# Routing spread over eight steps a group, a first tile inside attention, and rows stored by expert

## The edit

- The groups of routing end at blocks 7, 13, 21, 27 and 32 instead of 8, 15, 21, 27 and 32. The work of a group is cut into more pieces, one a step: an argmax over three steps, the ranks and positions over two, the choice of the expert over two; the last arithmetic on the first tiles' token numbers moves from VectorE to GpSimd. The ranks of the fourth group move behind attention.
- In attention's last step TensorE transposes the first tile before the last product with V, and makes the first half of the tile's first products between that product and the transposes of x.
- `xT_lo` of tile 2 is made before the second half of the tables.
- A tile's results go with a plain store to `y_rows`, at a start from a new table, so that an expert's rows follow each other without holes; the token numbers go beside them to `tok_rows`. The dense stage takes its rows in this order, and its results are scattered to `out` by indirect stores that GpSimd issues (24 of 128 rows).
- The first four blocks of rows of the dense stage are loaded while the last expert tiles run, and transposed before and between the halves of the last tile's second product. The 35 filling products on `win_hi` are dropped. The loads of `w_out` follow the loads of those rows.

```diff
 WARM_ROWS = (28, 7)
-GROUPS = ((0, 8), (8, 15), (15, 21), (21, 27), (27, NB))
+GROUPS = ((0, 7), (7, 13), (13, 21), (21, 27), (27, NB))
...
-PREPARE, W1_LOADS, W2_LOADS = 5, (20, 21, 22, 23), (25, 26, 27, 28)
-SPLIT_STEPS = ((23, 25), (28, 30))
+PREPARE, W1_LOADS, W2_LOADS = 5, (21, 22, 23, 24), (25, 26, 27, 28)
+SPLIT_STEPS = ((24, 26), (28, 30))
...
-    y_rows = nc.dram_tensor("y_rows", [N, D], F32).ap()
+    y_rows = nc.dram_tensor("y_rows", [N + P, D], F32).ap()
+    tok_rows = nc.dram_tensor("tok_rows", [N + P, 1], I32).ap()
...
     def x2T_bank(n, t):
-        return DH_ + t % 2 if isinstance(n, int) and 2 <= n < TG else DT + t % 2
+        return CH + t % 2 if isinstance(n, int) and 2 <= n < TG else DT + t % 2
...
         sp.wait_ge(h_done, tiles * 2)
         settle(sp)
-        for j in range(2):
-            load_wout(j)
-
-        sp.wait_ge(y_done, tiles + 1)
-        settle(sp)
...
-        sp.wait_ge(y_stored, tiles * 16)
+        sp.wait_ge(y_stored, last_tile(sp, 1) * 32)
         settle(sp)
...
         load_x2_pair(0, range(TG))
+        for j in range(2):
+            load_wout(j)
+        sp.dma_start(win_tail_raw[:, :, :], w_in.rearrange("(c p) f -> p c f", p=P)[:, :, WA:D2]).then_inc(win_tail_in, 16)
+        sp.wait_ge(y_done, tiles + 1)
+        settle(sp)
         for j in range(2, 4):
             load_wout(j)
-        sp.dma_start(win_tail_raw[:, :, :], w_in.rearrange("(c p) f -> p c f", p=P)[:, :, WA:D2]).then_inc(win_tail_in, 16)
+        sp.wait_ge(y_stored, tiles * 32)
+        settle(sp)
         load_x2_pair(1, range(2))
...
+        for n in range(N // P):
+            sp.dma_start(out_tok[:, n:n + 1], tok_rows[n * P:(n + 1) * P, :]).then_inc(tok_in, 16)
         with sp.Fori(0, NG - 2) as g:
             load_x2_pair(g + 1, range(2, TG))
             load_x2_pair(g + 2, range(2))
-            for t in range(TG):
-                store_out(g, t)
...
+        def soon_rows():
+
+            pool.wait_ge(soon_out, 1)
+            link(G_.tensor_scalar(soon_sum[:, 0:SOON], soon_raw[:, 0:SOON], float(TOK_BASE), None, ALU.mult))
+            link(G_.tensor_tensor(soon_sum[:, 0:SOON], soon_sum[:, 0:SOON], soon_raw[:, SOON:], ALU.add))
+            link(G_.tensor_scalar(soon_sum[:, SOON:], soon_sum[:, 0:SOON], 0.0, float(SKIP + 1), ALU.is_equal, ALU.mult))
+            link(G_.tensor_tensor(soon_sum[:, 0:SOON], soon_sum[:, 0:SOON], soon_sum[:, SOON:], ALU.add))
+            link(G_.tensor_scalar(soon_sum[:, 0:SOON], soon_sum[:, 0:SOON], -1.0, None, ALU.add))
+            G_.tensor_copy(idx[:, 0:SOON], soon_sum[:, 0:SOON]).then_inc(tables_done, 1)
+            pool.wait_ge(tables_done, 1)
+
...
-                if n == GROUPS[g][1] + 5:
+                if n == GROUPS[g][1] + 7:
...
-        def scatter(u):
+        def store_y(u):
             if not isinstance(u, int) or u >= 1:
-                pool.wait_ge(y_stored, 16 * u)
+                pool.wait_ge(y_stored, 32 * u)
                 settle(pool)
             nc.gpsimd.tensor_copy(sidx[:, :], idx[:, bass.ds(u, 1)]).then_inc(sidx_done, 1)
+            if isinstance(u, int) and u == 0:
+                pool.wait_ge(start_tab_done, 1)
+            at = pool.value_load(start_tab[0:1, bass.ds(u, 1)], min_val=0, max_val=N)
             pool.wait_ge(sidx_done, u + 1)
+            settle(pool)
+            pool.dma_start(tok_rows[bass.ds(at, P), :], sidx[:, :]).then_inc(y_stored, 16)
             pool.wait_ge(y_out, u + 1)
             settle(pool)
-            pool.indirect_dma_start(y_rows, bass.IndirectOffsetOnAxis(sidx[:, 0:1], 0), y_sb[:, :], None,
-                                    bounds_check=N - 1, oob_is_err=False).then_inc(y_stored, 16)
+            pool.dma_start(y_rows[bass.ds(at, P), :], y_sb[:, :]).then_inc(y_stored, 16)
 
         def fetch_gates(u):
             nc.gpsimd.tensor_copy(tidx[:, :], idx[:, bass.ds(u, 1)]).then_inc(tidx_done, 1)
...
-        split_wout(0)
-        scatter(last_u)
-        for f in range(1, ahead):
+        store_y(last_u)
+        pool.wait_ge(y_done, tiles + 1)
+        settle(pool)
+        for f in range(ahead):
             split_wout(f)
...
+        pool.wait_ge(tok_in, 16 * (N // P))
+        for g in range(NG):
+            for t in range(TG):
+                pool.wait_ge(*row_out(g, t))
+                pool.indirect_dma_start(out, bass.IndirectOffsetOnAxis(out_tok[:, g * TG + t:g * TG + t + 1], 0), out_sb[:, t, :], None,
+                                        bounds_check=N - 1, oob_is_err=False).then_inc(out_stored[t], 16)
+            for t in range(TG):
+                pool.wait_ge(out_stored[t], 16 * (g + 1))
+            pool.sem_inc(out_free, 1)
...
-        act.wait_ge(y_done, tiles + 1)
-        act.wait_ge(y_stored, tiles * 16)
-        settle(act)
...
-            V.tensor_tensor(first[:, lo:hi, :], lg[:, lo:hi, :], over_e(lmax[:, lo:hi], hi - lo), ALU.is_equal).then_inc(max_found, 1)
-            dve.wait_ge(max_found, g + 1)
+
+        def all_maximal(g):
+
+            lo, hi = GROUPS[g]
+            link(V.tensor_tensor(first[:, lo:hi, :], lg[:, lo:hi, :], over_e(lmax[:, lo:hi], hi - lo), ALU.is_equal))
+            link(V.tensor_tensor(first[:, lo:hi, :], first[:, lo:hi, :], over_i(const("e_minus8", QB), hi - lo), ALU.mult))
 
         def first_maximal(g):
 
             lo, hi = GROUPS[g]
-            link(V.tensor_tensor(first[:, lo:hi, :], first[:, lo:hi, :], over_i(const("e_minus8", QB), hi - lo), ALU.mult))
             link(V.tensor_reduce(emin[:, lo:hi], first[:, lo:hi, :], AX.X, ALU.min))
...
-        def positions(g):
+        def own_ranks(g):
 
             lo, hi = GROUPS[g]
             dve.wait_ge(rank_out, g + 1)
             link(V.tensor_tensor(rank[:, lo + g:hi + g, :], rank[:, lo + g:hi + g, :], onehot[:, lo:hi, :], ALU.mult))
+
+        def positions(g):
+
+            lo, hi = GROUPS[g]
             V.tensor_reduce(pos[:, lo:hi], rank[:, lo + g:hi + g, :], AX.X, ALU.add).then_inc(pos_done, 1)
 
-        def first_expert():
+        def most_chosen():
 
             so_far = rank[:, SURE + CHOICE, :]
             dve.wait_ge(rank_out, CHOICE + 1)
             link(V.tensor_reduce(most[:, :], so_far, AX.X, ALU.max))
             link(V.tensor_scalar(estar_e[:, :], so_far, most[:, 0:1], None, ALU.is_equal))
             link(V.tensor_tensor(estar_e[:, :], estar_e[:, :], const("e_minus8", QB), ALU.mult))
+
+        def choose_expert():
+
             link(V.tensor_reduce(estar[:, :], estar_e[:, :], AX.X, ALU.min))
             V.tensor_scalar(estar_tab[:, :], estar[0:1, :], float(E), None, ALU.add).then_inc(estar_done, 1)
 
         def soon_rows():
 
             dve.wait_ge(sorted_done, 1)
-            link(V.tensor_scalar(soon_sum[:, 0:SOON], ps[:, PL, SOON_AT:SOON_AT + SOON], float(TOK_BASE), None, ALU.mult))
-            link(V.tensor_tensor(soon_sum[:, 0:SOON], soon_sum[:, 0:SOON], ps[:, PL, SOON_AT + SOON:SOON_AT + 2 * SOON], ALU.add))
-            link(V.tensor_scalar(soon_sum[:, SOON:], soon_sum[:, 0:SOON], 0.0, float(SKIP + 1), ALU.is_equal, ALU.mult))
-            V.scalar_tensor_tensor(idx[:, 0:SOON], soon_sum[:, 0:SOON], -1.0, soon_sum[:, SOON:], ALU.add, ALU.add).then_inc(tables_done, 1)
+            V.tensor_copy(soon_raw[:, :], ps[:, PL, SOON_AT:SOON_AT + 2 * SOON]).then_inc(soon_out, 1)
 
...
+            if n == NB - 1:
+                xT_lo_evac(0)
...
                 if after == 2:
+                    all_maximal(g)
+                if after == 3:
                     first_maximal(g)
-                if after == 3:
+                if after == 4:
                     count(g)
-                if after == 4:
+                if after == 5:
                     ranks(g)
+                    own_ranks(g)
+                if after == 6:
                     positions(g)
-                if after == 5 and g == CHOICE:
-                    first_expert()
+                if after == 7 and g == CHOICE:
+                    most_chosen()
+                if after == 8 and g == CHOICE:
+                    choose_expert()
             if n == SORT_STEP + 1:
                 soon_rows()
             if is_block(n + 2):
...
-        xT_lo_evac(0)
+        ranks(IN_A - 1)
+        own_ranks(IN_A - 1)
+        positions(IN_A - 1)
         logits(IN_A)
         maximal(IN_A)
+        all_maximal(IN_A)
         first_maximal(IN_A)
...
+        V.scalar_tensor_tensor(hole[:, :], ntile[0:1, :], float(P), cnt[0:1, :], ALU.mult, ALU.subtract)
...
+        own_ranks(IN_A)
...
+        xT_lo_evac(2)
...
+        shape = [1, TCOLS, E]
+        link(V.tensor_tensor(order_tri[:, :, :], at_order[:, :, :], by_e(hole[:, :]), ALU.mult))
+        V.tensor_scalar(bumped_f[:, :], const("iota_tile", 1), float(SOON), bump[:, 0:1], ALU.is_ge, ALU.mult)
+        link(V.tensor_reduce(hole_q[:, :], order_tri[:, :, :], AX.X, ALU.add))
+        link(V.tensor_tensor(cmp_u[:, :, :], row(tend[0:1, :], shape, False), row(const("iota_tile", 1), shape, True), ALU.is_le))
```

(130 more changed lines are left out.)

14 lines of the change are left out of this document (5 added, 9 removed).

## What the kernel has to compute

```python
# attention: 4 batches, 8 heads, 768 positions, head size 64; chunk 32, left 16, right 8, 8 memory keys
scores = scale * q_c @ concat(mem_k, k_ctx).T
a = exp(scores - max); a /= sum(a) + 1e-9
x[chunk] = a @ concat(mem_v, v_ctx)              # x: 3072 tokens x 512

# experts: 8, hidden size 1024
logits = x @ w_gate + modality_bias[modality_id]
e_idx = argmax(logits, axis=1)                   # first maximum
gate_w = softmax(logits)[arange(N), e_idx]
for e in range(8):
    mask = e_idx == e
    y[mask] = gate_w[mask, None] * (relu(x[mask] @ w1[e]) @ w2[e])

# dense: 512 -> 2048 -> 512
h = y @ w_in
P = a[0] + a[1]*h + a[2]*h**2 + a[3]*h**3
Q = 1 + |b[0]|*|h| + |b[1]|*h**2
out = (P / (Q + 1e-6)) @ w_out
```

## The kernel as it stood

| stretch of the span, us | what runs | TensorE busy | VectorE busy | ScalarE busy | granted clock |
|---|---|---|---|---|---|
| 16 to 56 | attention, hardly any routing | 39.93 of 40 | 34.09 | 34.08 | 1.00 |
| 56 to 154 | attention with routing | 93.74 of 98 | 87.84 | 80.47 | 1.00 |
| 158 to 180 | first products of the experts | 21.58 of 22 | 14.97 | 4.88 | 0.84 |
| 180 to 210 | tables made, experts' tiles | 24.91 of 30 | 16.32 | 8.80 | 0.89 |
| 180 to 471 | experts' tiles | 285.92 of 291 | 91.59 | 86.02 | 0.99 |
| 495 to 505.8 | from experts to the dense stage | 8.85 of 10.8 | 1.61 | 1.68 | 1.00 |
| 535 to 620 | dense stage | 84.05 of 85 | 81.40 | 57.48 | 1.00 |
| 620 to 1048 | dense stage | 423.54 of 428 | 370.23 | 288.71 | 1.00 |

### Profiler output for the unedited kernel

How to read it: one execution, slowest core, us unless ns; L and a number is a source line. 1 busy time by engine, 2 the same in 40 slices (tenths; PEclk the granted TensorE clock), 3 DMA queues, 4 the chain that set the end, 5 groups by cost and what they waited for, 6 DMA issues and landing times.

```text
span 1047.7 us, 19418 instructions
## 1 busy us (share of the span) xinstructions
PE 1022.5 (98%) x5787; PEld 855.5 (82%) x5788; DVE 720.7 (69%) x1177; ACT 587.0 (56%) x1111; POOL 229.9 (22%) x351
## 2 busy tenths in 40 slices
PE   8999999899999999998899999999999999999998
PEld 5989887688888888887678888888888888888886
DVE  5889977532222422233599989888888988988886
ACT  5888872332222522232576676676667667667664
POOL 4454793133322233223245100000000000000000
PEclk9999998899999999999999999999999999999999
DMA  7787861511114211233410020011002001000101
GB/s 233 255 259 238 274 207 29 191 50 40 42 40 164 68 47 43 85 145 99 162 41 2 1 70 10 0 50 30 0 0 75 5 0 60 0 0 0 41 1 41
DMA packets 36635, 81.08 MB, mean 77 GB/s; under 512 B 6286, under 2 KB 7022, under 8 KB 36592
## 3 DMA queue, kind: packets, MB, share of 16 engines
q1 hardware_dynamic: 30496, 64.26, 18.5%
q0 software_dynamic: 6096, 16.27, 4.9%
HBM read 62.41 MB, written 19.41 MB: 78 GB/s over the span
## 4 chain that ended last, share of the span: by engine, by line
PE 87%; DVE 7%; issue 2%; ACT 1%; DMA 1%; DVEq 0%; SPq 0%; POOLq 0%; POOL 0%; ACTq 0%
PE ps L1652 8%; PE ps L1654 8%; PE ps L1653 8%; PE ps L1638 8%; PE ps L1640 8%; PE ps L1639 8%; PE ps L1525 4%; PE ps L1527 4%; PE ps L1526 4%; PE ps L1548 4%; PE ps L1550 4%; PE ps L1549 4%; PE ps L1419 3%; PE ps L1535 2%; PE ps L1398 1%
## 5 line engine op out<-in xcount | busy, mean ns | idle before, releaser
L1652 PE MATMUL ps<-wout_hi,gT_hi 128*128 128x512 f32 x384 | 151.4, 394 | 2.1 <-DVE gT_lo L1321 2.1
L1654 PE MATMUL ps<-wout_hi,gT_lo 128*128 128x512 f32 x384 | 149.7, 390 | 0.0
L1653 PE MATMUL ps<-wout_lo,gT_hi 128*128 128x512 f32 x384 | 149.6, 389 | 0.0
L940 ACT ACTIVATE den<-ps 128x512 f32<-128x512 f32 x96 | 57.4, 598 | 158.9 <-PE ps L1640 158.9
L1638 PE MATMUL ps<-x2T_hi,win_hi 128*128 (+1 forms) x336 | 130.9, 390 | 0.9 <-DVE num L1300 0.9
L1640 PE MATMUL ps<-x2T_hi,win_lo 128*128 (+1 forms) x336 | 130.8, 389 | 0.0
L1639 PE MATMUL ps<-x2T_lo,win_hi 128*128 (+1 forms) x336 | 130.7, 389 | 0.0
L1294 DVE TENSOR_TENSOR num<-num,ps 128x512 f32<-128x512 f32 x96 | 65.9, 686 | 44.2 <-ACT num L941 44.0
L1104 DVE TENSOR_TENSOR xT_lo<-ps,xT_hi 128x512 fp32r<-128x512 f32 x27 | 18.7, 691 | 110.0 <-ACT xT_hi L854 108.4
L898 ACT ACTIVATE h_sb<-ps 128x512 f32<-128x512 f32 x52 | 31.0, 597 | 110.6 <-PE ps L1527 105.4
L840 ACT ACTIVATE probs<-masked,negmax 96x128 f32<-96x128 f32 x256 | 80.2, 393 | 17.7 <-DVE negmax L1018 17.0
(11 more groups left out here) (217 smaller groups left out, 2230.9 us busy)
## 6 DMA issues: line engine op xcount, KB each, us to landing
w_raw<-moe_w SPq DMA_DIRECT2D x32, 512.0 KB, 5.9
qk_in<-qk SPq DMA_DIRECT2D x32, 448.0 KB, 5.6
v_in<-v SPq DMA_DIRECT2D x32, 260.0 KB, 4.6
x_rows<-x_sb SPq DMA_DIRECT2D x32, 192.0 KB, 2.7
out<-out_sb SPq DMA_DIRECT2D x24, 256.0 KB, 2.1
x_raw<-y_rows SPq DMA_DIRECT2D x22, 256.0 KB, 2.7
wout_raw<-moe_w_out SPq DMA_DIRECT2D x4, 1024.0 KB, 7.9
win_raw<-moe_w_in POOLq DMA_DIRECT2D x16, 224.0 KB, 5.0
```

The lines of the kernel that those rows point to most:

```text
L1652: mm(bank, gT_hi[:, gs, tok], wout_hi[:, f, :], start=f == 0, stop=False, skip_group_check=True)
L1653: mm(bank, gT_hi[:, gs, tok], wout_lo[:, f, :], start=False, stop=False, skip_group_check=True)
L1654: last = mm(bank, gT_lo[:, gs, tok], wout_hi[:, f, :], start=False, stop=f == FD - 1, skip_group_check=True)
```

## Forecast, written ahead of the run

TensorE's own work was taken to set the time nearly everywhere, with gains only where it waits or fills in. Terms -11, -3, -1.5, -3 and +1.5 gave -17, less 1 for disturbed gates: -16, so 1034 us, range 1025 to 1042.

## On the chip

Run time went up by 1.2%.

The changed kernel took 1062.47 us (median of 4 runs, 1060.37 to 1066.22) where the kernel before took 1049.87 us beside it: 1.0124 times as long, with a 95% interval of 1.0106 to 1.0141. The forecast was 1034 us, faster. In a later set, beside the kernel before at 1050.78 us, the same unedited kernel took 1077.92 us: 1.0253 times, 1.0225 to 1.0281. The kernel is slower in both; by how much differs between sets, and the experiments come back to that.

What follows compares the result with a forecast made beforehand.

Steps and rivals of the forecast that it cites:

- From experts to the dense stage: Between last expert product and first dense product: loading rows ahead leaves about 2 of 13.1 us, a gain of 11 us.
- gates that come late: At the last expert tiles: earlier row loads may delay the last gates, up to 3 us; 1 us taken in the sum.
- The stores among the tiles: At the expert tiles: two stores a tile from GpSimd instead of one, taken as hidden, with no term in the sum.
- The rival: Two stores lengthen GpSimd's chain past TensorE's tile: 1.5 us on each of 24 tiles, 36 us, 1070 us; slower 0.04.
- Attention: In attention's blocks, where routing on VectorE costs 8.0 us: cutting routing finer gives 3 us back.
- The last step: In attention's last step: the first products placed inside it fill another 1.5 us of TensorE's waiting.
- Tables: Before the third tile: its low part comes earlier, so 3 us of TensorE's 4.6 us wait behind the tables is gained.
- The clock: In attention's last step: the half-speed clock stays, 2.08 us for a product with V that takes 1.42.
- End: After the last row copy: indirect stores issued one by one by GpSimd cost 1.5 us more than direct ones.

## Afterwards

### Why the prediction was wrong

**The main cause** of the slower kernel is the storing of each tile's token numbers, 26 small stores of 512 bytes, together with the indirect stores of the results that these numbers serve. In one set of runs the changed kernel took 1077.9 us, the kernel before 1050.8, and the changed kernel without both 1045.3. In another set the kernel with the token stores left out took 1058.5 us (the kernel before 1050.0), and two that kept them, one with plain stores of the results and one with the first tile back behind attention, took 1073.8 and 1073.9. A tile's 512 bytes go in 16 pieces of 32; at most tiles the last of them arrived 6 to 10 us after issue, and the 256 KB of results behind them only after that, where without the token stores they landed 2.3 us after issue. Transfers on the other queue were held up too: 210 of SyncE's packets took over 0.9 us in the first profile of the changed kernel, against 39 before and 41 without the token stores. Why such small stores arrive so slowly is open.

**The step that failed** first of all: the forecast took the two stores a tile, where there had been one, as hidden, and put nothing for their landing into its sum. The first product with w_out started at 534.5 us in the first profile of the changed kernel and at 521.3 us without the token stores: 13.1 us for them up to there.

That is not the whole miss. The forecast of 16 us gained stands against 16.8 us lost in the profile. Of these 32.8 us, 15.1 lie before the third tile (7.5 forecast as gained, 7.6 lost), 6.1 among the tiles, 6.8 in the change of stages (10 forecast as gained, 3.2 found) and 4.8 at the end (1.5 forecast as lost, 6.3 found).

Point by point:

- **From experts to the dense stage** (forecast: 11 us gained by loading the first rows during the last tiles, less 1 for gates that come late). The mechanism was right. Without the token stores the time from the last tile's transposes of h to the first dense product fell from 24.0 to 12.3 us, a gain of 11.7. With them it was 20.2 us: the rows to be loaded early were stored late, and TensorE waited 6.8 us for them. The step that failed is that loading early makes the rows early; the loads wait for the tiles' stores, and how long those take was never put into the sum.
- **The stores among the tiles** (forecast: hidden; as a rival, 1.5 us more on each of 24 tiles, 1070 us, with the chance of slower at 0.04). The rival named the right place, GpSimd's chain, but its chance was far too small, and that its 1070 us lies between the 1062 and 1078 us measured is luck. It was priced as 36 us, the same delay on every tile; in the first profile the tiles together lost 6.1 us. Of this 5.2 are one tile that took 17.45 us where others take 12.29, and it went with the token stores; 0.9 stayed without them. The issue of a token store was 0.58 us; the landing was the cost.
- **Attention** (forecast: 3 us from finer routing). At most half of it came: from the first to the 31st product with V the kernel took 131.2 us instead of 132.8, but the same attention took from 131.0 to 132.7 us in the profiles of the other kernels, so even 1.5 us is not shown. The sum of VectorE's work is the same and the engine is nearly full.
- **The last step** (forecast: 1.5 us by filling a wait with the first tile's transposes and half of its first products). No gain is seen. The last product with V started at 154.1 us in both kernels, and took 2.5 us against 2.1. With the last rank products behind both halves of the first tile, instead of between them, VectorE's tables began 2.8 us later, and TensorE, its products already made, stood idle 3.2 us for them. With the first tile put back behind attention that idle time went, but in the kernel without token stores and with plain outputs the median changed by 0.65 us only, which is within the spread. The step that failed is that moving work earlier on TensorE shortens the chain; it moved the work on which VectorE's chain hangs behind it.
- **Tables** (forecast: 3 us gained, as 4.6 us of waiting for the third tile's low part goes). The low part did come in time, but TensorE still stood idle for 3.2 us at the same place: its own sequencer reads table entries there, and in the kernel before it did so inside the 4.6 us. So about 1.4 us could be gained (4.6 less 3.2), not 3. And GpSimd was made to wait for the new table of starts before its next gather, which does not need the table; the gather was issued at 198.7 us (185.3 in the kernel before), landed 5.5 us later, and TensorE waited 3.2 us for it. Issuing it before the wait gave 7.6 us (1044.7 to 1037.1 us, both without token stores and with plain outputs). The prediction had counted the longer table on VectorE's side alone.
- **The clock.** The prediction let it be except in the last step. Between 150 and 215 us the granted clock was 0.87 before and 0.79 in the first profile of the changed kernel. There it fell from 2.4 to 1.2 GHz behind such idle times (TensorE was idle for 3.2 us from 170.2 us, and had 1.2 GHz from 174.4 us), and a product took 0.43 us instead of 0.23, so that an exposed wait cost more than its own length. It does not do so by the same amount each time: a later profile of the same kernel has 0.87 in this stretch.
- **End** (forecast: 1.5 us lost, as indirect stores are issued one by one). It was 6.3 us. The mechanism was right and explains half of the size: four issues 1.28 us apart put the last landing 3.2 us further behind the last copy. The other half is the instruction with which GpSimd's program closes, a drain of 2.8 us in this profile, which now came behind the last landing; the prediction did not think of it. In the kernel without token stores it was 8.6 us.

With the token stores and indirect outputs taken out, the first tile behind attention and the gather before the wait, the kernel took 1037.1 us against 1050.8, a gain of 13.7 us. That this is close to the 16 forecast is luck and bears out one term only. In the profiles the stretch from experts to the dense stage gained 11.8 us, while all up to the third tile, where 7.5 were forecast, gained 0.6. That kernel does not compute the whole: carrying the token numbers in some way has a price that it leaves out.

### What to carry to other kernels

Price a store by the time to its landing and by what waits for the landing, not by its bytes or its issue: 512 bytes in 32-byte pieces held a queue longer than 256 KB did, and its time changed from set to set. When a change adds a table, look on every engine at what is placed behind the new wait, also work that needs nothing of the table. Before counting a wait as gained, look at what else the waiting engine does during it: part of the 4.6 us was its own reading of tables. When an engine is given work at the very end, its closing instructions come onto the path as well.

### What was not expected of the hardware

- The small stores' pieces arrive one by one, up to 1 us and more apart, over 4 to 8 us from first to last at most tiles, aligned to 512 bytes or not. Beside them packets of SyncE's queue took up to 7.2 us, and at most 1.8 us in the kernel before.
- The same program took 1062.5 us in one set of runs and 1077.9 us in another, while the kernel without such stores beside it moved by 0.9 us.
- GpSimd's closing drain takes 2.7 to 8.7 us. It costs nothing where GpSimd is done early (603.9 us in the kernel before) and all of it where GpSimd is last.
- TensorE's sequencer takes 0.3 us for each entry that it reads from a table in SBUF, and four such reads with the register work around them kept TensorE idle for 3.2 us (189.5 to 192.7 us).
- A plain store of 256 KB from GpSimd to rows shifted by any number of whole rows landed in 2.3 us, sooner than the indirect store of the same rows (2.8 us).
